# Order of the first and second matrix products inside a step of a two-layer MLP on TensorE

## The diff under test

From step 5 of the first layer on, a step waits for all that both of its halves need, and then does one product of `hidden` and one of `output` in turn, 24 in all. Steps 0 to 4, and the tail, keep the order of before. The products, their operands and their number are the same.

```diff
             def step(layer, c, f, w):
-                if not (layer == 0 and opening(c) and f < len(EARLY)):
-                    hidden(layer, c, f)
-                if b := back(layer, c, f, LAG):
-                    if layer == 0 and opening(c) and f == LAG:
+                late = back(layer, c, f, LAG)
+                if layer == 0 and opening(c) and f <= LAG:
+                    if f >= len(EARLY):
+                        hidden(layer, c, f)
+                    if late:
                         pe.wait_ge(r_ok, inverse_read(PAIRS - 1, 1))
-                    output(*b)
+                        output(*late)
+                    return
+                hidden_ready(layer, c, f)
+                output_ready(*late)
+                for j in range(KT):
+                    for part in range(3):
+                        hidden_product(layer, c, f, j, part)
+                        output_product(*late, j, part)
```

More of the change, by code:

```diff
@@ L538, in head_tail, with hidden_ready @@
                     spread_inverse(PAIRS - 1, c, ps_t[:, c, :])
-            def hidden(layer, c, f):
+            def hidden_ready(layer, c, f):
                 n, w = number(layer, c, f), layer * FT + f
@@ L558, in hidden, with hidden_product, output_ready @@
                     pe.wait_ge(h_cp, n - 2)
+            def hidden_product(layer, c, f, k, part):
                 z = hid(layer, c, f)[:, :]
[L560 to L569, removed]
+                w, x = ((0, x_hi), (0, x_lo), (1, x_hi))[part]
+                y = mm(z, w_tile(f, w)[:, k * P:(k + 1) * P], tokens(x, c, k),
+                       start=k == 0 and part == 0, stop=k == KT - 1 and part == 2)
+                if k == KT - 1 and part == 2:
+                    y.then_inc(g1_ok, 1)
+            def output_ready(layer, c, f):
                 n, w = number(layer, c, f), layer * FT + f
@@ L574, in output, with output_product @@
                 pe.wait_ge(wo_lo, w + 1)
+            def output_product(layer, c, f, m, part):
                 tiles = KT if layer == 0 else CT
[L576 to L593, removed]
-                    else:
[L596 to L603, removed]
@@ L604, in output @@
-                x.then_inc(g2_ok, 1)
-            def step(layer, c, f, w):
-                if not (layer == 0 and opening(c) and f < len(EARLY)):
-                    hidden(layer, c, f)
-                if b := back(layer, c, f, LAG):
-                    if layer == 0 and opening(c) and f == LAG:
-                        pe.wait_ge(r_ok, inverse_read(PAIRS - 1, 1))
-                    output(*b)
+                start, end = f == 0 and part == 0, f == FT - 1 and part == 2
+                if start and layer == 0 and not opening(c):
+                    pe.wait_ge(y_rd, KT * (c - 1) + m + 1)
@@ new lines, in output_product @@
+                if start and layer == 1:
+                    if opening(c):
+                        pe.wait_ge(y_rd, KT * (CH - 1) + m + 1)
+                    else:
+                        pe.wait_ge(o_cp, CT * (c - 1) + m + 1)
+                z = acc[m][:, :]
+                if layer == 0:
+                    w, g = ((2, g_hi), (2, g_lo), (3, g_hi))[part]
+                    y = mm(z, w_tile(f, w)[:, m * P:(m + 1) * P], g[:, f % 4, :], start=start, stop=end)
+                else:
+                    g, w = ((g_hi, 2), (g_hi, 3), (g_lo, 2))[part]
+                    y = mm(z, g[:, f % 4, m * P:(m + 1) * P], w_tile(f, w), start=start, stop=end)
@@ new lines, in output_product, with hidden, output @@
+                if m == tiles - 1 and part == 2:
+                    y.then_inc(g2_ok, 1)
+                elif end:
+                    y.then_inc(y_mm, 1)
+            def hidden(*tile):
+                hidden_ready(*tile)
+                for k in range(KT):
+                    for part in range(3):
+                        hidden_product(*tile, k, part)
+            def output(*tile):
+                output_ready(*tile)
+                for m in range(KT):
+                    for part in range(3):
+                        output_product(*tile, m, part)
@@ new lines, in step @@
+            def step(layer, c, f, w):
+                late = back(layer, c, f, LAG)
[3 more added lines that the diff above has]
+                    if late:
+                        pe.wait_ge(r_ok, inverse_read(PAIRS - 1, 1))
+                        output(*late)
[3 more added lines that the diff above has]
+                for j in range(KT):
+                    for part in range(3):
+                        hidden_product(layer, c, f, j, part)
+                        output_product(*late, j, part)
```

## What the kernel has to compute

```python
x = attention(q, k, v, mask from the signs of q @ proj, k @ proj)   # (1536, 512)
# layer 0: w_in (512, 2048), w_out (2048, 512)
h = x @ w_in
g = h * np.tanh(np.where(h > 20.0, h, np.log1p(np.exp(np.minimum(h, 20.0)))))
x = g @ w_out
# layer 1: the same shapes with w_in2, w_out2
h = x @ w_in2
g = (a[0] + a[1]*h + a[2]*h*h + a[3]*h**3) / (1 + abs(b[0])*abs(h) + abs(b[1])*h*h + 1e-6)
return g @ w_out2
```

## The kernel as it stood

| | before |
|---|---|
| median of 3 runs | 774.28 us |
| the profiled execution: its own time, and its span | 773.0 us, 771.2 us |
| TensorE matmul busy | 763.5 us (99%), 3816 products |
| VectorE, ScalarE, GpSimd busy | 674.2, 578.1, 597.7 us |
| granted TensorE clock | 1.00 of full speed |

### Its profile

The page is one execution under the profiler, slowest core; times in us unless marked ns, Lnnn a source line. Parts: engine busy times, 40 slices in busy tenths (PEclk is TensorE's granted clock), DMA queues, the critical chain, the costliest instruction groups (busy, mean ns, idle before and its releaser), DMA issues.

```text
span 771.2 us, 11615 instructions
## 1 busy us (share of the span) xinstructions
PE 763.5 (99%) x3816; PEld 649.1 (84%) x3816; DVE 674.2 (87%) x749; ACT 578.1 (75%) x1051; POOL 597.7 (77%) x506
## 2 busy tenths in 40 slices
PE   8999999999999999999999999999999999999998
PEld 5999999999998788888888888888888888888886
DVE  6899899898986999989887889979999898859984
ACT  6888888888885677776655767778878886758774
POOL 6678798789735999879776899869988687648864
PEclk9999999999999999999999999999999999999999
DMA  7655764855600233000000013201200100010001
GB/s 204 157 113 145 178 153 111 192 154 117 152 32 2 68 96 96 15 0 1 1 0 1 1 55 83 83 28 57 81 0 1 55 1 0 1 55 1 2 1 54
DMA packets 35243, 49.11 MB, mean 64 GB/s; under 512 B 3720, under 2 KB 20360, under 8 KB 35184
## 3 DMA queue, kind: packets, MB, share of 16 engines
q1 hardware_dynamic: 35184, 48.38, 23.8%
HBM read 26.42 MB, written 3.15 MB: 38 GB/s over the span
## 4 chain that ended last, share of the span: by engine, by line
PE 66%; POOL 2%; issue 0%; ACT 0%; POOLq 0%
PE bank L565 11%; PE bank L566 11%; PE bank L564 11%; PE bank L599 6%; PE bank L600 6%; PE bank L601 6%; PE bank L591 6%; PE bank L592 5%; PE bank L593 5%; POOL t_g L1088 1%; POOL t_u L1083 0%; POOL x_lo L1024 0%; POOL g_lo L1105 0%; POOL w_b L1123 0%; ACT t_u L713 0%
## 5 line engine op out<-in xcount | busy, mean ns | idle before, releaser
L1105 POOL TENSOR_TENSOR g_lo<-t_g,g_hi 128x512 fp32r<-128x512 f32 x96 | 125.2, 1304 | 66.0 <-ACT g_hi L752 66.0
L927 DVE RECIPROCAL bank<-t_d 128x512 f32<-128x512 f32 x48 | 160.9, 3352 | 13.7 <-ACT t_d L726 13.5
L938 DVE RECIPROCAL bank<-t_e 128x512 f32<-128x512 f32 x48 | 160.8, 3351 | 1.5 <-POOL t_e L1097 1.5
L833 DVE TENSOR_SCALAR_CACHE_REDUCE prob<-ps_s 128x768 f32<-128x768 f32 x96 | 90.9, 948 | 9.2 <-PE ps_s L457 6.7
L565 PE MATMUL bank<-x_lo,w_b 128*128 128x512 f32 x240 | 94.7, 395 | 0.0
L566 PE MATMUL bank<-x_hi,w_b 128*128 128x512 f32 x240 | 94.7, 395 | 0.0
L564 PE MATMUL bank<-x_hi,w_b 128*128 128x512 f32 x240 | 94.7, 394 | 0.0
L844 DVE TENSOR_TENSOR pt_lo<-ps_t,pt_hi 128x384 fp32r<-128x384 f32 x160 | 81.7, 552 | 13.6 <-ACT pt_hi L649 13.0
L631 ACT ACTIVATE prob<-prob,nmax 128x768 f32<-128x768 f32 x96 | 89.8, 936 | 2.7 <-DVE prob L833 2.3
L649 ACT ACTIVATE pt_hi<-ps_t 128x384 fp32r<-128x384 f32 x160 | 69.6, 487 | 27.1 <-PE ps_t L472 26.6
L472 PE MATMUL ps_t<-tab,prob 128*128 128x128 f32 x576 | 81.0, 276 | 1.1 <-DVE pt_lo L844 0.9
(11 more groups left out here) (135 smaller groups left out, 2086.0 us busy)
## 6 DMA issues: line engine op xcount, KB each, us to landing
w_raw<-moe_w_in_dram SPq DMA_DIRECT2D x32, 256.0 KB, 2.7
w_raw<-moe_w_out_dram SPq DMA_DIRECT2D x32, 256.0 KB, 2.7
q_raw<-q_dram SPq DMA_DIRECT2D x8, 384.0 KB, 4.3
k_raw<-k_dram SPq DMA_DIRECT2D x8, 384.0 KB, 4.9
v_raw<-v_dram SPq DMA_DIRECT2D x8, 384.0 KB, 5.0
out_dram<-w_raw SPq DMA_DIRECT2D x12, 256.0 KB, 2.2
qb<-q_hi SPq DMA_DIRECT2D x15, 192.0 KB
qa<-q_hi SPq DMA_DIRECT2D x15, 192.0 KB
```

The costliest lines, as they stand in the source:

```text
L833: nc.vector.tensor_scalar(prob[:, t % 3, :].rearrange("p (o k) -> p o k", o=2), ps_s[:, t % 2, :, 0:HALF], MASKED, FAR, ALU.min, ALU.min, ...
L927: nc.vector.reciprocal(inverse[:, :], t_d[:]).then_inc(rc_ok, 1)
L938: nc.vector.reciprocal(inverse[:, :], t_e[:, j, :]).then_inc(rc_ok, 1)
L1105: tt(g_lo[:, f % 4, :], t_g[:, f % 2, :], g_hi[:, f % 4, :].bitcast(F32), ALU.subtract).then_inc(gl_ok, 1)
```

## Expected

From step 5 on TensorE was taken as the bound, its products following without a gap. The kernel before, 774.28, plus 2.7 (opening) and 2.0 (tail) gave 779.0 us, range 774.0 to 784.0.

## Timing with the edit

The edit cost 0.56% of the run time.

With the two halves of a step alternating, the kernel takes 777.62 us (median of 5 runs, 777.06 to 779.15); the kernel before takes 773.54 us (median of 5). The ratio is 1.0056, 95% interval 1.0045 to 1.0067: slower by 4.1 us. The profiled execution took 777.62 us with a span of 775.8 us, against 771.2 us before.

A forecast was written before the change was run, and what follows sets the result against it.

The forecast's parts named there:

- The opening, forecast as 2.7 us: At step 5, all 24 products start only once g_lo is there, at 260.9 us: 2.7 us more, never given back.
- The tail, forecast as 2.0 us: At the end, the last tile's sums come 2.5 us later against 0.5 us of slack, so TensorE waits 2.0 us.
- Chunk borders may add a little: At chunk borders, where ScalarE reads the sums, a little more time may be added; no size given.
- the steady steps: In steady steps tiles are four steps apart, so needing g_lo earlier and ending sums about 2.5 us later fits.
- I expect the mean spacing to stay: From 263.76 to 765.14 us, TensorE's product starts keep their mean spacing of 0.2283 us, since order removes no work.
- its rival with 0.225 us: Over 2184 interleaved products, alternating banks shortens spacing to 0.225 us: 7.2 us less, 771.8 us; chance of faster 0.14.

## Review

### Why the prediction was right, and where its account was not

**The main cause of the measured 4.1 us is new waiting of TensorE for g_lo, the low half of the hidden tile, at three places.** Alternating one to one makes a step wait at its start for what it used to need only half way, and ends its own sums 2.5 us later. In the trace the waits are 2.1 us at step 5, 0.9 us at step 57 and 1.8 us before the last output, where the kernel before has one of 0.2 us. With the order of before put back in the steps that would wait and in those that make the last output late (5 to 16, 57 to 64, 92 to 95), and 67 steps still alternating, these waits were gone and the kernel took 772.92 us against 773.28, a ratio of 0.9992 (0.9981 to 1.0003). A stretch at half clock behind the first wait is a smaller part: two of the five executions of the changed kernel kept a clock of 1.00 throughout and took 777.06 and 777.16 us, some 0.5 us under the median; the two with the lowest clock, 0.997 and 0.996, took 778.90 and 779.15 us.

**The opening, forecast as 2.7 us.** The forecast let one step, taken for step 5, begin only when g_lo of its older tile was there, instead of half way, and counted this once. The mechanism was right: the output half had no slack there, and the loss was never given back. The step was the wrong one. The place that it read as step 5 is step 6; step 5 itself had to wait for the g_lo of tile 1 (it ended 1.95 us after the step's start in the trace of before), for 2.1 us. Behind that wait the granted clock fell, and eight products stood 0.43 us apart instead of 0.23, 1.6 us in all. That delay covered the wait of step 6 that had been forecast; in an execution that kept the full clock (with only the last step put back) step 6 did wait, 0.9 us, and step 7 was 3.05 us late for 3.44, each counted from the first product of the MLP. From step 7 on TensorE was 3.3 us late, so the term was 0.6 us too small. What sets it is the pace of the opening chunk, not the one step: up to step 16 every g_lo came after the start of its step. With steps 5 and 6 put back the wait moved to step 7, 2.7 us long with 14 products at half clock behind it, and the kernel took 779.47 us, no less than with all steps alternating.

**The tail, forecast as 2.0 us.** The forecast was that the last tile's sums end 2.5 us later, its g_lo too, and that 0.5 us of slack takes the rest. Right in size and reason: from the last sums to the last g_lo it is 10.2 us in both traces, and the last output started 4.5 us late after a tail that began 2.5 us late. The reason was a little too narrow. With only the last step put back, 0.9 of the 1.8 us wait stayed, because the tile before it, late as well, held VectorE with its reciprocal (3.35 us); with the last four put back the wait was gone.

**"Chunk borders may add a little".** 1.0 us was added at step 57, in the middle of a chunk: GpSimd and VectorE were still splitting weights of the second layer there, and g_lo had been 0.73 us behind the step's start in the trace of before. The forecast gave no number for a further place and took the steady steps to fit; the timeline of before held this one.

**"I expect the mean spacing to stay".** This step failed: spacing gave back 1.85 us. One of its grounds was a miscount. The forecast put 2196 starts between 263.76 and 765.14 us, 0.2283 us apart, close to the lowest spacing it saw, 0.2271; with the steps numbered right there are 2172, 0.2308 us apart, so there was room below. (By that mean its rival with 0.225 us would have been 12.7 us, and not 7.2.)

The weights of tiles 0 to 5 lie in the array `w_a`, those of 6 to 15 in `w_b`. In steps whose halves both take weights from `w_b` alternating shortened the step from 5.54 to 5.44 us, below anything that such steps showed before; in steps with `hidden` from `w_a` and `output` from `w_b` it lengthened it, from 5.50 to 5.56 us. With only 20 steps of the first kind alternating, and none that waits, the kernel took 771.31 us, a ratio of 0.9974 (0.9965 to 0.9984), so this part of the change is a gain by itself. It went the way of the rival that was named (alternating shortens the spacing), at a quarter of the rival's 7.2 us, and made the result 4.1 us instead of the forecast 4.7: the terms 3.3, 1.0, 2.0 and -1.85 add up to 4.5 us in the traces. That the sum came so near is in part luck: 0.6 us too little for the opening and 1.0 us missing at step 57 were offset by spacing.

Why spacing depends on the pair of tiles isn't settled, and the pair isn't all: in one execution six steps with both halves from `w_b` took 5.68 us in the order that took 5.44 elsewhere. Placing the weight tiles elsewhere in memory would be the test, and wasn't tried.

### What to carry to other kernels

Merging two halves of a loop body merges their waits too: each half then waits for the later of both at the start, and the first half delivers later. Before such a change, list for every iteration how long its inputs lie ready at the new place of need, for ramp-up, busy stretches and the end, and not for one steady step: here the opening steps, a few steps around 57 and the last one paid for all. Alternate where the list shows slack, and keep the old order elsewhere and in the last steps: that alone took the edit from 0.56% slower to even with the kernel before (0.9992). The 0.26% of gain came only when, of these steps, just the 20 alternated whose own spacing had become shorter.

### What the runs showed of the hardware

- A wait of TensorE of 2.1 us was followed by eight products at half clock in one execution and by none in another (granted clock 1.00) with the same wait; after a wait of 2.7 us it was 14. At 0.43 us for 0.23 that is 1.6, 0 and 2.8 us: the cost behind such a wait varied by more than the wait's length tells.
- At full granted clock, products of 128 by 128 by 512 in this 32-bit format, each with its own weight load, start 0.2267 to 0.2333 us apart by the mean of nearly every step without a wait (5.44 to 5.60 us for 24), and in one execution 0.2367 us for six steps around 300 us, whose products stood 0.2267 apart in another execution in the same order. The Trainium skill, page "TensorE: Matmul & The Clock Gate", section "Back-to-back issue gap", gives N/2.4 + 2.5 ns, 216 ns for 512 columns, as the gap of a single product in isolation. No twelve products in a row in these traces come down to it; the lowest mean is 0.2266 us.
